# Regrouping the small routing products between the hidden products of a fused attention and two-layer expert kernel

### Which function is being tuned?

```python
attn_out = _attn_ref(q, k, v, M_prev, z_prev, beta)      # (2, 8, 576, 64)
x = attn_out.transpose(0, 2, 1, 3).reshape(1152, 512)

# dense layer
h = x @ w_in
g = np.where(h >= 1, h, np.where(h <= -1, 0.0, (h + 1) ** 2 / 4))
x = g @ w_out

# experts
logits = x @ w_gate                                      # (1152, 8)
expert_idx = np.argmax(logits, axis=1)
gate_w = softmax(logits)[np.arange(N), expert_idx]
for i in range(N):                                       # places, in token order, at most capacity
    e = expert_idx[i]
    if counts[e] < capacity:
        disp[e, counts[e]] = x[i]; pos[i] = counts[e]; counts[e] += 1; keep[i] = True
h = np.maximum(np.einsum('ecd,edf->ecf', disp, w1), 0.0)
y = np.einsum('ecf,efd->ecd', h, w2)
out[i] = gate_w[i] * y[expert_idx[i], pos[i]]            # where kept, else 0
```

### Which lines change?

The order of issue changes on TensorE and on VectorE; no product and no VectorE operation is added or dropped. The four logits products of a chunk now come in one run, behind the second tile pair of the next chunk (the last chunk's between the experts' first products). The routing matrix's parts come in two runs instead of four. The ranks of the first chunk move from the end of chunk 1 to chunk 2 beside the logits, the list beside the positions, the names beside the next logits; the VectorE work on each moves to a later tile pair.

```diff
 # VectorE, chunk(c, first), for d in range(ND + 1)
                     if c > 0 and d == 7:
                         gates_of(c)
-                    if c == 1 and d == ND:
+                    if c == 2 and d == 3:
                         rank_tokens()
-                    if c == 2 and d == 5:
+                    if c == 2 and d == 6:
                         few_table()
-                    if c == 3 and d == 1:
+                    if c == 3 and d == 2:
                         few_names()
-                    if first and 1 < d < ND:
+                    if first and d in (2, 3):
                         turn_wout(d)
+                    if first and d > 4:
+                        turn_wout(d - 1)
...
             chunks(dve, chunk)
+            copy_lt(NCH)
             hidden_lo(0)
             hidden_lo(1)
-            copy_lt(NCH)
...
 # TensorE, chunk(c, first), for d in range(ND)
-                    if first and d in (3, 5, 7):
-                        gate_part((d - 3) // 2)
+                    if first and d == 4:
+                        gate_part(0)
+                        gate_part(1)
                     if c > 1 and d == 1:
-                        logits(c - 1, NQ - 2)
-                        logits(c - 1, NQ - 1)
-                    if not first and d == ND - 3:
-                        logits(c, 0)
-                        logits(c, 1)
+                        for q in range(NQ):
+                            logits(c - 1, q)
...
-                    if c == 1 and d == 7:
+                    if c == 2 and d == 1:
                         ranks()
-                    if c == 2 and d == 4:
+                    if c == 2 and d == 5:
                         list_tokens()
-                    if c == 3 and d == 0:
+                    if c == 3 and d == 1:
                         name_others()
                 if first:
                     hidden(1, 0)
-                    gate_part(NGROUP - 1)
+                    gate_part(2)
+                    gate_part(3)
                     first_result()
                     hidden(1, 1)
...
             def route_between(f):
-                if f < 2:
-                    logits(NCH - 1, NQ - 2 + f)
+                if f == 1:
+                    for q in range(NQ):
+                        logits(NCH - 1, q)
```

### Where does the old version spend its time?

One profiled execution on the slowest core, in us unless ns is written; L12 is line 12 of the kernel. 1 busy time (PEld: TensorE's weight loads), 2 busy tenths in 40 slices (PEclk: granted clock), 3 DMA queues, 4 the chain that ended last, 5 costly groups with the idle time before them and its releaser, 6 DMA issues.

```text
span 288.4 us, 6560 instructions
## 1 busy us (share of the span) xinstructions
PE 280.0 (97%) x2459; PEld 239.5 (83%) x2459; DVE 205.3 (71%) x550; ACT 155.5 (54%) x345; POOL 133.1 (46%) x153
## 2 busy tenths in 40 slices
PE   6899999999999999999999999999999999999993
PEld 6666677677677988888899998989898989899972
DVE  6999998988967269697787567884687655677040
ACT  1888978978976244545564146244635455751020
POOL 5479999999989200190777001101331133300023
PEclk9999999999999999999999999999999999999998
DMA  9987999798456700000000163962302410876902
GB/s 162 159 204 169 170 220 225 108 210 240 149 155 139 235 4 2 0 2 0 2 0 2 20 104 51 366 227 48 61 9 38 74 17 0 308 276 212 368 21 77
DMA packets 80327, 34.87 MB, mean 121 GB/s; under 512 B 71793, under 2 KB 71801, under 8 KB 79780
## 3 DMA queue, kind: packets, MB, share of 16 engines
q1 hardware_dynamic: 77604, 33.14, 46.9%
q10 hardware_dynamic: 2416, 0.59, 1.2%
q0 software_dynamic: 272, 0.67, 0.7%
HBM read 28.46 MB, written 6.01 MB: 120 GB/s over the span
## 4 chain that ended last, share of the span: by engine, by line
PE 95%; DVE 2%; issue 1%; POOL 1%; POOLq 0%
PE bank_a L1940 18%; PE bank_b L1940 18%; PE bank_out L1896 6%; PE bank_b L2001 5%; PE bank_pt L2001 5%; PE bank_pt L1850 4%; PE bank_b L1874 4%; PE bank_a L1794 3%; PE bank_b L2207 2%; PE bank_a L2207 2%; PE bank_a L2217 2%; PE bank_b L2217 2%; PE bank_out L1973 2%; PE bank_b L1794 2%; PE bank_a L1789 2%; PE bank_out L1893 2%
## 5 line engine op out<-in xcount | busy, mean ns | idle before, releaser
L762 POOL TENSOR_SCALAR prob<-prob,rl,gate_loc 128x512 f32<-128x512 f32 (+3 forms) x64 | 41.8, 671 | 2.7 <-DVE rl L1297 2.5
L1940 PE MATMUL bank_a<-x_hi,win_hi 128*128 128x288 f32 (+2 forms) x128 | 39.2, 306 | 0.0
L1940 PE MATMUL bank_b<-x_hi,win_hi 128*128 128x288 f32 (+2 forms) x128 | 38.4, 300 | 0.0
L1036 ACT ACTIVATE g_raw<-bank_a,biases 128x576 f32<-128x576 f32 (+2 forms) x16 | 11.9, 743 | 48.5 <-DVE sq L1385 48.5
L1940 PE MATMUL bank_b<-x_hi,win_lo 128*128 128x288 f32 (+2 forms) x128 | 37.8, 295 | 0.0
L1940 PE MATMUL bank_a<-x_hi,win_lo 128*128 128x288 f32 (+2 forms) x128 | 37.8, 295 | 0.0
L1940 PE MATMUL bank_b<-x_lo,win_hi 128*128 128x288 f32 (+2 forms) x128 | 37.7, 295 | 0.0
L1940 PE MATMUL bank_a<-x_lo,win_hi 128*128 128x288 f32 (+2 forms) x128 | 37.7, 295 | 0.0
L956 ACT ACTIVATE prob<-prob,negmax 128x512 f32<-128x512 f32 (+3 forms) x64 | 35.3, 553 | 3.9 <-DVE negmax L1255 3.7
L791 POOL TENSOR_TENSOR x_lo<-xT,x_hi 128x1152 fp32r<-128x1152 f32 (+2 forms) x4 | 10.7, 2668 | 49.7 <-ACT x_hi L975 49.7
L1392 DVE TENSOR_TENSOR g_raw<-g_raw,sq 128x576 f32<-128x576 f32 (+2 forms) x32 | 30.7, 960 | 1.0 <-ACT sq L1037 0.8
(11 more groups left out here) (318 smaller groups left out, 759.5 us busy)
## 6 DMA issues: line engine op xcount, KB each, us to landing
w_sb<-in_moe_w_dram SPq DMA_DIRECT2D x6, 2048.0 KB, 11.4
win_raw<-in_moe_w_in_dram SPq DMA_DIRECT2D x4, 1024.0 KB, 6.5
wout<-in_moe_w_out_dram SPq DMA_DIRECT2D x4, 1024.0 KB, 5.8
out_dram<-zero_row SPq DMA_DIRECT2D x8, 288.0 KB
x_d<-x_rows SPq DMA_DIRECT2D x32, 72.0 KB, 2.1
v_sb<-in_v_dram SPq DMA_DIRECT2D x16, 128.0 KB, 2.9
qn<-in_q_dram SPq DMA_DIRECT2D x24, 72.0 KB, 5.6
kn<-in_k_dram SPq DMA_DIRECT2D x24, 72.0 KB, 3.4
```

The lines of the kernel that those rows point to most:

```text
L762: pool.tensor_scalar(prob[u][:, h, :], prob[u][:, h, :], rl[:, c:c + 1], gate_loc[:, 2 * j + h:2 * j + h + 1], ALU.mult, ALU.mult).then_in ...
L1036: act.activation(g_raw[:, 2 * d:2 * d + 2, 0:w], h_bank(d, w), ACT.Relu, bias=biases[:, 1:2]).then_inc(s_re, 1)
L1940: last = pe.matmul(h_bank(d, WIDTHS[c])[:, t, :], w[:, m, f:f + P], x_part(x, c)[:, m, :], start=(m == 0 and n == 0), stop=(m == KT - 1 an ...
```

### How long did it take before?

| what | value |
|---|---|
| median of 3 runs | 290.1 us (289.64 to 290.69) |
| profiled execution, its own time | 290.11 us |
| its span in the profile | 288.4 us |
| TensorE products (PE) | 280.0 us busy, 97% of the span |
| TensorE weight loads (PEld) | 239.5 us, 83% |
| VectorE (DVE) | 205.3 us, 71% |
| ScalarE (ACT) | 155.5 us, 54% |
| GpSimd (POOL) | 133.1 us, 46% |
| mean granted TensorE clock | 0.996 of full speed |

### Faster or slower?

The edit cost 1.2% of the run time.

The changed kernel takes 293.73 us (median of 5 runs, 293.59 to 294.09) against 290.37 us before in the same comparison (289.64 to 290.75): ratio 1.0118, 95% interval 1.0105 to 1.0131, or 3.4 us more. The direction was as forecast; the loss is some twice the forecast one.

What follows compares the result with a forecast made beforehand. TensorE, busy 97% of the span, was taken as the bound: 3.2 us of new stand less 1.6 us saved by six joined runs makes 1.6 us slower, 291.7 us, range 290.6 to 292.6.

Steps and rivals of the forecast that it cites:

- The wait: Token logits of chunk 2 wait for VectorE's last rank step, landing near 203.8 us; TensorE stands 3.2 us.
- The price of the stand: TensorE at chunk 2's token logits: the stand costs its own 3.2 us, with no slower products counted behind it.
- Merging the matrix parts: Routing matrix's parts on TensorE: two of the four join other runs, each saving about 0.27 us.
- Joining the routing runs: Last chunk's first logits, ranks, list and names each join another run on TensorE, saving about 0.27 us each.
- The 0.27 us: Saving per joined run, read at the ranks: 0.46 us extra, of which the small products fill 0.19.

### Why was the prediction right in direction and too small by half?

The main cause of the 3.4 us: the last step of the rank work on VectorE now lies behind a clip that waits for the hidden products in front of the token logits, and the token logits of chunk 2 wait for that step. TensorE stands 3.25 us, and then runs the next tile pair partly at the lower clock, which costs 1.54 us more. With that one step moved a tile pair earlier and all else kept, the kernel took 289.35 us instead of 293.73 and was 0.24% faster than before (ratio 0.9976, 0.9966 to 0.9986).

- **The wait was right.** The prediction read from the order of issue that the last rank step would end near 203.8 us and cost TensorE 3.2 us. In the trace it ended at 203.79 (start 203.25, 0.54 us), and the token logits came 3.55 us after the last hidden product instead of 0.14, so 3.41 us more.
- **The price of the stand was the term that failed.** The sum, 3.2 us of stand less 1.6 us saved, counted the stand at its own length and took TensorE back up at its old pace; what follows a stand it put at nothing, without a reason. The pair behind it took 4.80 us instead of 3.26 at a granted clock of 0.65, 1.54 us that the sum did not have. Filled with 26 transposes that nobody needs, the same late token logits were followed by a pair of 3.27 us at clock 1.00, and the kernel took 292.25 us, inside the range forecast (290.6 to 292.6). Shortened from 3.25 to 2.22 us, by putting the rank work in front of the terms, the stand was still followed by a pair of 4.80 us (292.56 us in all). Cut to 0.42 us, with the rank work a tile pair earlier, it was followed by one of 3.26.
- **The Trainium skill on this point.** In "TensorE: Matmul & The Clock Gate", Part 1, "What's actually happening", it says that TensorE's default state is throttled and that activity releases it. The traces agree: the clock fell after a stand without products (0.65) and did not where products filled it (1.00).
- **Merging the matrix parts lost time.** The prediction gave it two runs saved at 0.27 us each, 0.54 us. TensorE's busy time in their stage fell by only 0.14 us (28.23 to 28.09), because the merged pairs themselves ran longer: 2.28 us and, less its stand, 2.23 against 2 x 1.07 alone. Why they do stays open. On top came a stand of 0.61 us in the second pair, for the last turn of `w_out`, moved one tile pair later on a busy VectorE. So the stage grew by 0.47 us (28.23 to 28.70), and it was back at 28.24 with the four runs put back. The loss is shown in the stage; in the total time it stays within the spread (289.18 us with four runs against 289.35 with two).
- **Joining the routing runs was worth more than said, and not where it was said.** The prediction gave four joins (the last chunk's first logits, ranks, list, names) 4 x 0.27 = 1.1 us. The routing stage without gap, longer token logits and slow pair is 1.71 us shorter, and 1.69 by the same reckoning with the rank work a tile pair earlier and the parts in four runs. The 0.27 us came from the ranks, which alone cost 0.46 us; the small products were counted there to the start of the last one (186.25). Counted to the next hidden product (186.34) they fill 0.28 us, and 0.28 is what the ranks add behind the logits: 0.18 saved. In the same way the list adds 0.25 us instead of 0.36 and the names 0.10 instead of 0.30, so these three save some 0.5 us instead of 0.8. The other 1.2 us are the logits', of which the prediction had 0.27: with the positions their runs cost some 8.8 us before and 7.5 after. That split was read from the traces; no run tries the joins one by one.
- **The Trainium skill on runs.** "TensorEngine Tiling (Array Packing)", "Key Properties", says that a change of tiling mode drains TensorE. The traces agree in kind on the way in: from the last hidden product (128*128) to logits (128*32), ranks (96*8), list (8*8) or names (8*128) that stand first in a run pass 0.22 to 0.23 us, to positions (96*96) or token logits (128*96) 0.12 to 0.14, the pace of the hidden products. What part of this is a drain they don't show.
- **Luck.** The other terms that were off partly cancelled: the matrix parts came out 1.0 us worse than forecast, the routing joins 0.6 better, the gap and the token logits 0.3 worse, the rest of the span 0.3 better. That the whole miss, 1.9 us of the span, lies near the clock's 1.54 is chance.

Put together: +3.41 stand, +0.09 token logits, +1.54 lower clock, +0.47 matrix parts, -1.71 joins, -0.3 elsewhere: 3.5 us, the growth of the span. The joins' figure is the rest of the routing stage, so that the sum closes by itself; the run with the parts put back is what checks it.

### What carries over to other kernels?

When a step moves on one engine, look up what on the other engines waits for it by name, and what now stands in front of it in its own queue: here one tile pair later in VectorE's order turned a gain of 0.24% into a loss of 1.2%. Count a stand of a saturated TensorE at more than its length where a trace shows slower products behind such a stand (here 1.54 us behind 2.22 and 3.25 us, nothing behind 0.42); if the stand can't be avoided, products that keep the engine busy can win that part back (here 26 transposes: 292.25 us against 293.73). A merged run saves only where its inputs are ready: the matrix parts saved 0.14 us and stood 0.61 for an input that came later.

### What was not expected of the hardware?

- A stand of 2.22 us cost the pair behind it as much as one of 3.25 us: 4.80 us against 3.26, clock 0.64 and 0.65. One of 0.42 us cost it nothing, and behind the 0.61 us in the stage of the matrix parts the clock stayed at 1.00. No run tries a length between 0.61 and 2.22 us there.
- The lower clock need not be there when TensorE resumes: behind the 2.22 us stand (the rank work in front of the terms) six hidden products still ran at the old pace, the clock at 1.00, and the fall to 0.24 us each came 0.9 us after the first of them (203.39 to 204.27). Behind the 3.25 us stand of the changed kernel the first products were slow already.
